# Order of routing rows and relu tiles on VectorE, and the place of the routing sums on TensorE

## What was changed

VectorE no longer does the relu tile of up group 3 before the first round. In each of the first three rounds it does `sink_rows` first, then relu tiles (3; 4 and 5; 6 and 7), then `sink_cols`. TensorE takes the first sum after up group 4 (was 3), the second after 6 (was 5), and the third after two steps of the down groups (was after up group 7); of the later ones the last two stand one step further. The sum of the third round keeps bank 7. As the third round now lies in the down groups, the permission for the first three of them (`s_yev`) is given once the logits have been read out of bank 7, and that for the fourth, which takes bank 7, after the third round.

```diff
-        UP_ROUNDS = {0: 3, 1: 5, 2: 7}
-        DOWN_ROUNDS = {8: 3, 13: 4, 18: 5, 23: 6, 28: 7}
+        UP_ROUNDS = {0: 4, 1: 6}
+        DOWN_ROUNDS = {2: 2, 8: 3, 13: 4, 18: 5, 24: 6, 29: 7}
 
         def sum_bank(r):
-            return 7 if r in UP_ROUNDS else HB - 1
+            return 7 if r < 3 else HB - 1
...
             link(nc.vector.tensor_tensor(out=prob[:, :, :], in0=logits[:, :, E:2 * E], in1=prob[:, :, :],
                                          op=ALU.add))
+            dve.sem_inc(s_yev, HB - 1)
...
             link(nc.vector.tensor_reduce(neg_lmax[:, :], bank[7][:, 0:P], AX.X, ALU.max, negate=True))
-            relu_rest(0, LOGIT_AT + 1)
             dve.wait_ge(s_sexp, 1)
             assert sink[0] == SINK_BASE
             for r in range(SINK_ROUNDS):
                 sink_rows()
-                if r in UP_ROUNDS:
-                    for f in range(UP_ROUNDS[r] + 1, UP_ROUNDS.get(r + 1, FT - 1) + 1):
-                        relu_rest(0, f)
+
+                for f in ((3,), (4, 5), (6, 7))[r] if r < 3 else ():
+                    relu_rest(0, f)
                 sink_cols(r)
-                if r == max(UP_ROUNDS):
-                    dve.sem_inc(s_yev, HB)
+                if r == 2:
+                    dve.sem_inc(s_yev, 1)
             first_outputs(0)
```

## What the kernel has to compute

```python
logits = x @ w_gate
logits = logits - logits.max()
P = np.exp(logits)
for _ in range(8):
    P /= P.sum(1, keepdims=True) + 1e-09
    P /= P.sum(0, keepdims=True) + 1e-09
    P *= N / E
out = np.zeros((N, D), dtype=np.float32)
for e in range(E):
    h = np.maximum(x @ w1[e], 0.0)
    ye = h @ w2[e]
    out += P[:, e:e + 1] * ye
```

## Baseline

| | before |
|---|---|
| time, median of 3 runs (lowest, highest) | 1471.46 us (1468.68, 1474.47) |
| profiled execution: time, span | 1471.52 us, 1469.7 us |
| TensorE busy | 1435.1 us (98%) |
| VectorE busy | 401.8 us (27%) |
| ScalarE busy | 328.1 us (22%) |
| GpSimd busy | 240.7 us (16%) |
| granted TensorE clock, mean (1 is full speed) | 0.99 |
| matmuls of the up groups, each of three lines x960 | about 376 us |
| matmuls of the down groups, each of three lines x960 | about 375 us |

### Profiler output for the unedited kernel

The page is one execution under the profiler, slowest core; times in us unless marked ns, Lnnn a source line. Parts: engine busy times, 40 slices in busy tenths (PEclk is TensorE's granted clock), DMA queues, the critical chain, the costliest instruction groups (busy, mean ns, idle before and its releaser), DMA issues.

```text
span 1469.7 us, 18012 instructions
## 1 busy us (share of the span) xinstructions
PE 1435.1 (98%) x6694; PEld 1197.5 (81%) x6694; DVE 401.8 (27%) x804; ACT 328.1 (22%) x616; POOL 240.7 (16%) x115
## 2 busy tenths in 40 slices
PE   6998799999999999999999999999999999999999
PEld 5996688888888888888888888888888888888887
DVE  8774331111212111222111212111122133333222
ACT  4673110211221021122001212110221132233111
POOL 5243100310220032013002200300220031013000
PEclk9999899999999999999999999999999999999999
DMA  8332100210120011002001100200110011001000
GB/s 258 99 102 83 34 0 0 72 43 0 44 70 0 0 57 57 0 17 83 14 0 57 57 0 0 86 29 0 57 57 0 0 57 58 0 14 43 29 29 29
DMA packets 23419, 60.12 MB, mean 41 GB/s; under 512 B 2656, under 2 KB 9824, under 8 KB 22368
## 3 DMA queue, kind: packets, MB, share of 16 engines
q1 hardware_dynamic: 23392, 59.80, 12.4%
HBM read 56.64 MB, written 3.15 MB: 41 GB/s over the span
## 4 chain that ended last, share of the span: by engine, by line
PE 90%; issue 5%; POOL 3%; DVE 1%; DMA 0%; ACT 0%; POOLq 0%; DVEq 0%
PE bank L1017 15%; PE bank L1019 15%; PE bank L1018 15%; PE bank L1033 15%; PE bank L1034 15%; PE bank L1035 15%; POOL up_lo L321 2%; DVE xT_lo L808 0%; POOL up_lo L329 0%; DMA cnt_i<-counts 0%; PE bank L1000 0%; DVE hid_lo L722 0%; DVE near L506 0%; ACT hid_hi L419 0%; DVE cnt_f L497 0%
## 5 line engine op out<-in xcount | busy, mean ns | idle before, releaser
L1017 PE MATMUL bank<-xT_hi,up_hi 128*128 (+1 forms) x960 | 376.7, 392 | 3.8 <-issue 2.2
L1018 PE MATMUL bank<-xT_lo,up_hi 128*128 (+1 forms) x960 | 375.6, 391 | 1.0 <-issue 1.0
L1019 PE MATMUL bank<-xT_hi,up_lo 128*128 (+1 forms) x960 | 376.1, 392 | 0.0
L1033 PE MATMUL bank<-down_hi,hid_hi 128*128 128x512 f32 x960 | 375.1, 391 | 0.9 <-DVEq L785 0.9
L1034 PE MATMUL bank<-down_lo,hid_hi 128*128 128x512 f32 x960 | 374.6, 390 | 0.0
L1035 PE MATMUL bank<-down_hi,hid_lo 128*128 128x512 f32 x960 | 374.5, 390 | 0.0
L419 ACT ACTIVATE hid_hi<-bank 128x512 fp32r<-128x512 f32 x192 | 114.9, 599 | 882.0 <-PE bank L1019 882.0
L722 DVE SCALAR_TENSOR_TENSOR hid_lo<-bank,hid_hi 128x512 fp32r<-128x512 f32 x192 | 132.9, 692 | 414.7 <-ACT hid_hi L419 414.7
L329 POOL TENSOR_TENSOR up_lo<-raw,up_hi 128x1024 fp32r<-128x1024 f32 x40 | 94.7, 2402 | 814.0 <-ACT up_hi L348 814.0
L1017 PEld LDWEIGHTS bank<-xT_hi,up_hi 128*128 128x128 f32 x960 | 181.6, 189 | 42.4 <-issue 4.6
L1018 PEld LDWEIGHTS bank<-xT_lo,up_hi 128*128 128x128 f32 x960 | 181.3, 189 | 39.8 <-issue 1.7
(11 more groups left out here) (104 smaller groups left out, 627.6 us busy)
## 6 DMA issues: line engine op xcount, KB each, us to landing
raw<-w_up SPq DMA_DIRECT2D x40, 512.0 KB, 3.3
raw<-w_down SPq DMA_DIRECT2D x40, 512.0 KB, 3.3
k_sb<-k_band SPq DMA_DIRECT2D x4, 1024.0 KB, 8.5
v_sb<-v_band SPq DMA_DIRECT2D x4, 1024.0 KB, 10.7
y<-acc SPq DMA_DIRECT2D x12, 256.0 KB, 2.0
q_sb<-qT SPq DMA_DIRECT2D x8, 256.0 KB, 6.3
q_sb<-qT SPq DMA_DIRECT2D x8, 128.0 KB, 3.1
k_sb<-k_band SPq DMA_DIRECT2D x2, 512.0 KB, 7.6
```

Of the source, the lines that this page charges most:

```text
L1017: pe.matmul(bank[f % HB][:, :], hi, x_hi, start=(k == 0), stop=False)
L1018: pe.matmul(bank[f % HB][:, :], hi, x_lo, start=False, stop=False)
L1019: last = pe.matmul(bank[f % HB][:, :], lo, x_hi, start=False, stop=(k == KT - 1))
L1033: pe.matmul(dst, hid_hi[:, f, cols], down_hi[:, f, :], start=(f == 0), stop=False)
```

## Measured

New time over old: 0.9862, so faster.

The changed kernel takes 1451.52 us (median of 4 runs, 1448.11 to 1454.08), the kernel before 1471.53 us (median of 4). The ratio is 0.9862, with a 95% interval of 0.9833 to 0.9892, so 16 to 25 us less: faster clear of the scatter, by a little over 1%. The forecast was 1453 us.

A forecast was written before the change was run, and what follows sets the result against it. TensorE, busy for 98% of the span, was taken to bound the kernel. 11.1 us idle plus 3 x 2.5 us slow clock, less about 0.5 us for joints, is 18 us: 1471.5 - 18 = 1453 us, range 1449 to 1459.

The forecast's parts named there:

- all of the saving should arrive: From the first feed-forward chunk the path continues on TensorE alone to the end, so the whole 18 us shortens the kernel.
- 11.1 us of idle time: First feed-forward chunk: TensorE's three stops for routing sums, 10.2 us together, and 0.9 us before the down products, would go.
- 3 x 2.5 us for the lower clock: Matmuls behind each of the three routing-sum waits run at a lower clock, costing about 2.5 us more per wait.
- 0.5 us off for joints: About 0.5 us taken off the gain for joints on TensorE that don't close wholly.
- the rows of a round at 2.0 us: VectorE's routing rows take about 2.0 us, within the group of about 2.8 us that TensorE has before the sum.
- The way to the other side: Late relu tiles starve TensorE in the last up groups and at the down products: four 6 us waits, 1477 us; slower: 0.02.

## Looking back

### Why the prediction was right

**The main cause.** Before the change TensorE stood still four times in the first feed-forward chunk: 3.40, 3.42 and 3.42 us for the column partials of three routing rounds, and 0.92 us ahead of the down groups. Behind the first of them, which the rows above show, the timeline of the kernel before has the other three:

```profile
157.64 0.39 PE L1000 MATMUL bank<-col_part,ones 128*128 128x8 f32 x2 [3.42 <-DVE col_part L753]
...
168.64 0.60 PE L1000 MATMUL bank<-col_part,ones 128*128 128x8 f32 x2 [3.42 <-DVE col_part L753]
...
170.16 0.79 PE L1033 MATMUL bank<-down_hi,hid_hi 128*128 128x512 f32 x1 [0.92 <-DVEq L785]
```

VectorE had done a relu tile of 0.69 us, for which it first waited for ScalarE, ahead of each set of rows, and in the second and third round the column step too (155.49 to 156.18 us in the second). After the change none of these waits is there. The stretch that holds them, from the turning of the logits ahead of up group 2 to the first up matmul of the second chunk, is 41.39 us long, not 60.42. With the new order and places kept, but the rows made late again by added VectorE work, TensorE idled 12.64 us, the stretch took 59.34 us and the kernel 1470.19 us, level with the kernel before in the same comparison (1469.88 us). So the wait is the cause, not the order as such.

**It lay on the path and nothing gave it back.** The prediction said that all of the saving should arrive. From the end of the stretch to the end of the span every one of the six kernels that were run took 1274.02 to 1274.10 us.

**The terms.** The forecast took 11.1 us of idle time, 3 x 2.5 us for the lower clock behind the three waits, and 0.5 us off for joints: 18 us. The stretch gave 19.03 us. The idle time was right (11.16 us). The clock was a little too large: the slow stretches ran from 145.97 to 151.24 (12 steps), 157.88 to 161.59 (9 steps) and 170.16 to 175.38 (12 steps); at 0.227 us a step, the pace at full clock (14 steps in 3.18 us, 144.89 to 148.07 after the change), they cost 2.5, 1.7 and 2.5 us, 6.7 us together, where the forecast had 7.5. The joints had the wrong sign: the forecast took 0.5 us off for them, and the other 1.2 us of the gain lie there. After two of the waits the sum itself was slow (0.59 and 0.60 us, and behind the first 0.44 us to the next matmul, against 0.28 and 0.14 after the change), and a wait shows only from the modelled end of the last matmul, 0.16 us later than the pace would have started the next one (0.39 - 0.227). The two misses have opposite signs, 0.8 us too much for the clock and 1.7 us too little for the joints, so that the sum of 18 us was only 1 us low.

The forecast also took the rows of a round at 2.0 us, from the first round. In the second and third they took 1.37 us (156.21 to 157.58, 167.22 to 168.59), and after the change 1.39 us in the first. In the first round before, one of their instructions took 0.81 us in place of 0.17, while a GpSimd instruction ran (last section). These 0.64 us are part of that wait of 3.40 us, and the slack behind the sums after the change was larger than reckoned.

The granted clock in 142 to 170 us was 0.79 before and 1.00 after. While it stood at 0.50, which is the 1.2 GHz level (146 to 151.2 us before the change), matmuls started every 0.427 us; at 1.00 (2.4 GHz) every 0.227 us. The Trainium skill ("TensorE: Matmul & The Clock Gate", section "Wait — 56ns, not 53.3ns?") gives 426.7 and 215.7 ns for 512 columns. This trace agrees on the first and shows 11 ns more for the second.

**The medians.** The median fell by 20.0 us (interval 16 to 25), where the stretch gives 19.0. The profiled runs differ by 21.1 us, and 2.1 us of that came ahead of the stretch, in code that the change doesn't touch. In that same code the profiled runs of the six kernels took between 133.16 and 135.71 us, so this part is taken for scatter between runs. TensorE's clock over the first 40 us was 0.96 in that run of the changed kernel and 0.91 in the five others, but this doesn't explain all of it, for one of the five took 133.82 us.

**What stood against it.** The way to the other side was that late relu tiles would starve TensorE. Some came later: after the change VectorE begins tile 4 at 145.09 us, 2.3 us after ScalarE began its part of it (142.78), where tile 3 still follows after 0.70 us in both kernels. But no up group waited for one, for its bank is needed only four groups on, and no wait stands ahead of the down groups either. Late tiles do show there if the down groups are made to wait for the third round. With the third sum put back after the last up group, and the permission for the down groups after that round, they waited 1.95 us, and the stretch took 43.52 us.

**Order or place.** The prediction took both together. The new VectorE order alone left waits of 0.58 and 1.95 us and took 1457.08 us, the new places with the early permission, in the old order, left 0.77, 0.71 and 2.06 us and took 1458.80 us, against 1469.88 for the kernel before. They overlap: the first avoids the tile in front of the rows, the second gives TensorE a group to do meanwhile. (0.72 of the 0.77 us are again a row instruction of 0.90 us in place of 0.17, while GpSimd ran.) Only together, with the permission for the down groups given early, do they reach zero.

### What to carry to other kernels

When a small serial chain is threaded through a busy engine's work, look at both ends of each handover: what the helper engine does ahead of the partial result, and how much work the busy engine has between the point where the input can start and the point where it is wanted. Work that is needed four groups later goes behind work that is needed next. Price a wait on TensorE from the trace as its length plus what the slow matmuls behind it lose; here four waits, 11.2 us together, cost 19.0 us. Take the helper's time from more than one round: the rows took 1.99 us in the round that was read and 1.37 us in the two after it.

### What the runs showed that was not expected

- Equal waits cost unequally. A wait of 1.95 us ahead of the down groups was followed by nine matmuls in 3.74 us, 1.7 us more than at full clock, in the kernel with the new order alone, and by no slow one in the kernel with only the third sum put back; there the next matmuls started 0.33 and 0.23 us apart. After 2.06 us with the new places alone the clock fell too, 1.3 us after the matmuls had started again (sum at 159.37, eight slow steps from 160.65 to 164.04). Waits of 0.58, 0.71, 0.77 us were followed by no slow matmul. The Trainium skill ("TensorE: Matmul & The Clock Gate", section "What's actually happening") says that the stretch at the lower clock varies from run to run, as the monitor runs free of the program. The runs agree as far as they go: the mean granted clock of the four runs of the changed kernel was 0.995 to 1.000, and within the one trace of the kernel before 12, 9 and 12 slow steps stand behind waits of 3.4, 3.4 and 0.9 us (the last just behind another of 3.4). Why one wait of 1.95 us was followed by slow matmuls and the other not stays open.
- Some VectorE instructions took as long as a GpSimd instruction beside them. In the kernel with the rows made late, most of the 48 added instructions took 0.286 us, but three took 2.45, 2.33 and 2.35 us, so that the 16 of a round took 9.31, 5.12 and 7.19 us. Each long one began 0.06 to 0.17 us after the start of a GpSimd instruction and ended 0.08 us after its end. The first two, with the GpSimd instruction ahead of each (for VectorE: count, shortest/median/longest in ns, first and last start):

```profile
140.74 2.42 POOL L330 TENSOR_TENSOR down_lo<-raw,down_hi 128x1024 fp32r<-128x1024 f32 x1 [5.53 <-ACT down_hi L349]
L781 DVE TENSOR_SCALAR lmax_diag<-ident,lmax_part x1: 2447/2447/2447, 140.8 to 140.8; 128x128 f32<-128x128 f32 x1
...
145.04 2.41 POOL L330 TENSOR_TENSOR down_lo<-raw,down_hi 128x1024 fp32r<-128x1024 f32 x1 [1.88 <-ACT down_hi L349]
L781 DVE TENSOR_SCALAR lmax_diag<-ident,lmax_part x1: 2325/2325/2325, 145.2 to 145.2; 128x128 f32<-128x128 f32 x1
```

The third began at 161.12, behind a GpSimd instruction of 2.42 us at 160.97. In the second round (151.97 to 157.1 us) GpSimd did nothing, and none of the 16 took over 0.289 us. The kernel before has the same at the first rows, and between 125 and 200 us only there:

```profile
142.19 2.34 POOL L329 TENSOR_TENSOR down_lo<-raw,down_hi 128x1024 fp32r<-128x1024 f32 x1 [5.54 <-ACT down_hi L348]
...
143.75 0.81 DVE L748 TENSOR_SCALAR row_sum<-row_sum 128x12 f32<-128x12 f32 x1
...
156.50 0.17 DVE L748 TENSOR_SCALAR row_sum<-row_sum 128x12 f32<-128x12 f32 x1
```

In that stretch of the six kernels' traces six VectorE instructions took over 0.4 us longer than usual, and all six ended 0.03 to 0.11 us after a GpSimd instruction. DMA traffic isn't the cause: there was none from 141 to 143 us, in the first of the long ones. Other VectorE instructions ran beside GpSimd at their usual length, such as relu tiles of 0.69 us, so not every kind is held. No kernel was run with the GpSimd work moved, so the link rests on these times.
